# Order of back products and norms in attention groups, and the start of the top-1 part, changed

## What was changed

Six edits. In a group, the back products go from the end of TensorE's turn to just behind the scores, and VectorE's norms from behind the copy of the heads to ahead of it. On GpSimd the first fetch of w_split for expert place 0 goes from pair 12 to pair 13; the scatter of the last batch goes ahead of the fetches of the second expert's w_split, of which the second comes behind a split. That split, of chunk 3 of the first expert, moves from VectorE to GpSimd. The rows of tile 3 go to the second x_rows buffer with a semaphore of their own, and are fetched behind those of tile 2.

```diff
--- before.py
+++ after.py
@@ -292,6 +292,7 @@
         route_done = sem("route_done")
         scattered = sem("scattered")
         xrows_in = sem("xrows_in")
+        fourth_in = sem("fourth_in")
         xt_turned = sem("xt_turned")
         xt_hi = sem("xt_hi")
         xt_lo = sem("xt_lo")
@@ -343,7 +344,7 @@
         BACK_LAG = PV_LAG + 1
         MASK_MADE = 6
         SCATTER_AFTER = {2 * PAIRS + 2: (0, 0, 3), 2 * PAIRS + 3: (0, 3, QT), 3 * PAIRS: (1, 0, 3), 3 * PAIRS + 1: (1, 3, QT)}
-        HI_AFTER = {12: (0,), 14: (1, 2), 15: (3,)}
+        HI_AFTER = {13: (0,), 14: (1, 2), 15: (3,)}
         ZERO_AFTER = 2
         RAW_AFTER = NP - 3
         TURN_EARLY = GROUPS + PV_LAG - 1
@@ -430,7 +431,7 @@
             return isinstance(i, int) and i == 1
 
         def x_buffer(i):
-            return 1 if second_early(i) else 0
+            return i % 2 if isinstance(i, int) and i <= EARLY + 1 else 0
 
         def h_parts(i):
             return (hh_early, hl_early) if second_early(i) else (hh_sb, hl_sb)
@@ -656,9 +657,11 @@
             split(0, 0, 0, TOP1_ORDER[0])
             split(0, 0, 1, TOP1_ORDER[1])
             pool.wait_ge(logits_summed, B)
-            for i in range(2):
-                load_hi(1, second, i, TOP1_ORDER[i])
             scatter(B - 1)
+            load_hi(1, second, 0, TOP1_ORDER[0])
+            pool.wait_ge(split_done, 3)
+            split(0, 0, 3, TOP1_ORDER[3])
+            load_hi(1, second, 1, TOP1_ORDER[1])
             pool.wait_ge(xrows_in, 16)
             for i in range(2, CHUNKS):
                 load_hi(1, second, i, TOP1_ORDER[i])
@@ -972,7 +975,10 @@
             h_high(1)
             act.wait_ge(row_table, 1)
             load_rows(EARLY, (scattered, 16 * RT))
-            xt_high(EARLY, True)
+            fourth = x_row(EARLY + 1)
+            act.wait_ge(xt_turned, EARLY)
+            act.dma_start(xr_sb[:, x_buffer(EARLY + 1), :], xs_dram[bass.ds(fourth, P), 0:D]).then_inc(fourth_in, 16)
+            xt_high(EARLY, False)
             act.wait_ge(tile_tables, 1)
             total = tiles_total(act)
             move_aux(EARLY)
@@ -1348,6 +1354,12 @@
                     for hd in range(2):
                         for j in steps_of(i):
                             mask_scores(j, hd)
+                if i == TURN_EARLY + 1:
+                    xt_low(0)
+                for n in pairs_due(i, LOW_TILES - 1, BACK_LAG):
+                    norm(n, 0)
+                for n in pairs_due(i, QT - 1, BACK_LAG):
+                    norm(n, 1)
                 for b in batch_due(i, RANK_AT):
                     read_ranks(b)
                 if 0 <= i - PV_LAG < GROUPS:
@@ -1355,12 +1367,6 @@
                 for n in pairs_due(i, QT - 1, 2):
                     sum_den(n)
                     turn_den(n)
-                if i == TURN_EARLY + 1:
-                    xt_low(0)
-                for n in pairs_due(i, LOW_TILES - 1, BACK_LAG):
-                    norm(n, 0)
-                for n in pairs_due(i, QT - 1, BACK_LAG):
-                    norm(n, 1)
                 if i == ALIBI_AT:
                     alibi(H - 1)
                 for b in batch_due(i, 0):
@@ -1404,7 +1410,6 @@
 
             split_down(2)
             h_low(0)
-            split_down(3)
 
             first_id = past8[0:1]
             full = sel[:].rearrange("p t e -> p (t e)")[:, 0:E1 * (nt + EARLY)].rearrange("p (e t) -> p e t", e=E1)
@@ -1641,8 +1646,12 @@
             def turn_rows(i):
                 if isinstance(i, int) and i < EARLY:
                     pe.wait_ge(early_in[i], 16)
+                elif isinstance(i, int) and i == EARLY:
+                    pe.wait_ge(xrows_in, 16)
+                elif isinstance(i, int) and i == EARLY + 1:
+                    pe.wait_ge(fourth_in, 16)
                 else:
-                    pe.wait_ge(xrows_in, (i + (1 - EARLY)) * 16)
+                    pe.wait_ge(xrows_in, (i - EARLY) * 16)
                 for c in range(DC):
                     last = turn(ps[:, x_bank(i), c * P:(c + 1) * P], xr_sb[:, x_buffer(i), c * P:(c + 1) * P], ident[:])
                 last.then_inc(xt_turned, 1)
@@ -1655,6 +1664,9 @@
                         mm(ps[:, PV_BANK, 0:2 * P], ident[:], mask[:], start=True, stop=True)
                 if i < GROUPS:
                     scores(i)
+                if 0 <= i - BACK_LAG < GROUPS:
+                    for j in steps_of(i - BACK_LAG):
+                        back(j)
                 if 0 <= i - TURN_LAG < GROUPS:
                     for j in steps_of(i - TURN_LAG):
                         turn_probs(j)
@@ -1666,9 +1678,6 @@
                     for b in batch_due(i, RANK_AT):
                         pe.wait_ge(consts, CONSTS)
                         rank(b)
-                if 0 <= i - BACK_LAG < GROUPS:
-                    for j in steps_of(i - BACK_LAG):
-                        back(j)
                 if i == TURN_EARLY:
                     turn_rows(0)
 
```

## The computation

```python
# q, k, v: (4, 8, 576, 64); D = 512, F = 1024, N = 2304 tokens
scores = scale * np.matmul(q, k.transpose(0, 1, 3, 2))      # causal, window 128, ALiBi bias
attn = softmax(scores)
x = (attn @ v)  ->  (N, 512)
# top-1 mixture, 8 experts
logits = x @ w_gate; expert_idx = argmax(logits); gate_w = softmax(logits)[expert_idx]
for e in range(8):
    out[mask] = gate_w[mask, None] * (np.maximum(x[mask] @ w1[e], 0.0) @ w2[e])
# dense mixture, 4 experts
for e in range(4):
    out += p[:, e:e + 1] * (np.maximum(x @ w1[e], 0.0) @ w2[e])
```

## Where the time went without the edit

| | |
|---|---|
| time, median of 3 runs | 1184.68 us (1184.14 to 1190.28) |
| the profiled execution: its time, its span | 1185.71 us, 1183.9 us |
| PE busy | 1159.6 us (98%) |
| DVE, ACT, POOL busy | 695.2, 428.1, 779.6 us |
| chain that ended last, by engine | PE 93%, DVE 2%, DMA 2%, issue 1%, POOL 1% |

### Profiler output for the unedited kernel

The page is one execution under the profiler, slowest core; times in us unless marked ns, Lnnn a source line. Parts: engine busy times, 40 slices in busy tenths (PEclk is TensorE's granted clock), DMA queues, the critical chain, the costliest instruction groups (busy, mean ns, idle before and its releaser), DMA issues.

```text
span 1183.9 us, 19555 instructions
## 1 busy us (share of the span) xinstructions
PE 1159.6 (98%) x6626; PEld 1014.9 (86%) x6627; DVE 695.2 (59%) x1549; ACT 428.1 (36%) x908; POOL 779.6 (66%) x613
## 2 busy tenths in 40 slices
PE   8999998999999999999999999999999999999997
PEld 6887776888888889999999999999999999999996
DVE  6778782222222276666666666666666666666664
ACT  7777711211111253333333333334333333333330
POOL 5657657566666656568578776587588776666552
PEclk9999999999999999999999999999999999999999
DMA  5555779788889231312222232122222232211111
GB/s 165 157 188 189 286 245 365 277 314 317 294 323 334 111 109 37 100 63 79 80 72 72 81 116 98 52 78 77 71 72 72 89 108 71 71 52 60 67 36 54
DMA packets 44718, 162.90 MB, mean 138 GB/s; under 512 B 9568, under 2 KB 15712, under 8 KB 30304
## 3 DMA queue, kind: packets, MB, share of 16 engines
q1 hardware_dynamic: 27760, 106.64, 26.5%
q0 software_dynamic: 7520, 43.07, 9.8%
q10 hardware_dynamic: 9360, 12.17, 3.0%
HBM read 142.58 MB, written 19.36 MB: 137 GB/s over the span
## 4 chain that ended last, share of the span: by engine, by line
PE 93%; DVE 2%; DMA 2%; issue 1%; POOL 1%; POOLq 0%; ACT 0%; ACTq 0%; DVEq 0%
PE ps L1855 33%; PE ps L1798 29%; PE ps L1711 9%; PE ps L1695 8%; PE ps L1618 3%; PE ps L1601 3%; PE ps L1589 3%; PE ps L1632 2%; DMA x_rows<-x_by_expert 2%; PE ps L1722 1%; PE ps L1647 1%; PE ps L1750 0%; PE ps L1655 0%; DVE w_split L1402 0%; POOL qk_lo L585 0%
## 5 line engine op out<-in xcount | busy, mean ns | idle before, releaser
L1545 DVE SCALAR_TENSOR_TENSOR out_sums<-ps,share_token,out_sums 128x512 f32<-128x512 f32 x270 | 202.4, 750 | 131.2 <-PE ps L1855 130.1
L1798 PE MATMUL ps<-x_hi,w_hi 128*128 128x384 f32 x672 | 225.0, 335 | 1.2 <-DVE h_lo L1529 1.2
L1855 PE MATMUL ps<-w_hi,h_hi 128*128 128x512 f32 x576 | 225.2, 391 | 0.0
L1798 PE MATMUL ps<-x_lo,w_hi 128*128 128x384 f32 x672 | 225.1, 335 | 0.0
L1855 PE MATMUL ps<-w_hi,h_lo 128*128 128x512 f32 x576 | 224.9, 390 | 0.0
L1798 PE MATMUL ps<-x_hi,w_lo 128*128 128x384 f32 x672 | 224.8, 335 | 0.0
L1855 PE MATMUL ps<-w_lo,h_hi 128*128 128x512 f32 x576 | 224.7, 390 | 0.0
L757 POOL TENSOR_TENSOR w_lo<-w_raw,w_hi 128x1024 fp32r<-128x1024 f32 x48 | 115.0, 2396 | 157.1 <-ACT w_hi L1018 157.0
L639 POOL TENSOR_TENSOR w_split<-w_raw,w_split 128x2048 fp32r<-128x2048 f32 x30 | 137.8, 4601 | 62.9 <-DMA w_split<-weights 41.6
L1045 ACT ACTIVATE h_hi<-ps 128x384 fp32r<-128x384 f32 x192 | 90.5, 493 | 206.3 <-DVE ps L1514 152.2
L752 POOL TENSOR_TENSOR w_lo<-w_raw,w_hi 128x1024 fp32r<-128x1024 f32 x48 | 116.1, 2418 | 55.3 <-ACT w_hi L1029 55.2
(11 more groups left out here) (233 smaller groups left out, 1776.4 us busy)
## 6 DMA issues: line engine op xcount, KB each, us to landing
w_raw<-weights SPq DMA_DIRECT2D x80, 1024.0 KB, 4.8
w_split<-weights POOLq DMA_DIRECT2D x32, 1024.0 KB, 7.9
qk_raw<-q_k_turned SPq DMA_DIRECT2D x16, 576.0 KB, 5.1
v<-v_tiles SPq DMA_DIRECT2D x16, 320.0 KB, 3.4
y_sorted<-y ACTq DMA_DIRECT2D x20, 256.0 KB, 4.5
x_rows<-x_by_expert ACTq DMA_DIRECT2D x19, 256.0 KB, 6.1
x_by_expert<-zeros SPq DMA_DIRECT2D x16, 260.0 KB, 5.4
y_parts<-y_sorted SPq DMA_DIRECT2D x24, 128.0 KB, 4.7
```

The costliest lines, as they stand in the source:

```text
L1545: v.scalar_tensor_tensor(out=a_, in0=ps[:, 4 + t % 3, :], scalar=share_, in1=a_, op0=ALU.mult, op1=ALU.add).then_inc(acc_done, 1)
L1798: last = mm(ps[:, bank, 0:HALF_T], wt[:, w, c * P:(c + 1) * P], xt[:, c, x, :], start=(k == 0), stop=(k == 3 * KC - 1))
L1855: last = mm(ps[:, 4 + t % 3, :], ht[:, f, t * P:(t + 1) * P], wt[:, f, :], start=(k == 0), stop=(k == n - 1))
```

## Timing with the edit

Change in run time: +0.33%.

The changed kernel took 1190.18 us (median of 20 runs, 1186.53 to 1196.14), the kernel before 1186.28 us in the runs beside them (20 runs, 1184.14 to 1191.31). The ratio is 1.0033, 95% interval 1.0021 to 1.0045: 3.9 us slower. The profiled execution took 1188.61 us, its span is 1186.7 us against 1183.9 us.

A forecast was written before the change was run, and what follows sets the result against it. The prediction took TensorE, 98% busy, as the bound, so only its few gaps could be won. Its terms, -2.0 + 1.2 - 1.1 + 1.3 = -0.6 us, gave 1184.1 us, range 1180.0 to 1187.5.

The forecast's parts named there:

- The wait of pair 13 for the low part of k and q, 2.0 us, goes: Attention: TensorE's gap where pair 13's scores wait for GpSimd's low part closes with the later first weight fetch, -2.0 us.
- The order brings nothing while the loop is full: Attention's full loop: the new order inside a group gains nothing, since TensorE has no gap there to fill.
- The last turns cost about 1.2 us: End of attention, no scores left: VectorE's copy of 0.42 us and its signals are exposed about twice, +1.2 us.
- Attention as a whole, forecast as 0.8 us shorter: Attention: 2.0 us gained at pair 13 against 1.2 us lost in the last turns.
- The wait for the rows of tile 3, 1.08 us, goes, and the fetch for tile 4 keeps its own wait: Start of the top-1 part: tile 3's rows are there when wanted, -1.1 us; tile 4's fetch still starts behind tile 3's turn.
- The tables come up to 1 us earlier and the rows of tile 2 some 1.3 us later: Start of the top-1 part: tables up to 1 us earlier, yet tile 2's rows 1.3 us later, +1.3 us.
- Two weight fetches fall into the quiet stretch of the rows: Tile 2's rows, before in 4.62 us, now have weight fetches near; a rows fetch among weight fetches took 8.64 us.
- The sum: Whole kernel: -2.0 + 1.2 - 1.1 + 1.3 = -0.6 us, giving 1184.1 us, within 0.5% of before.

## Review

### Why the prediction was wrong

The prediction was 1184.1 us, 0.6 us below before, in a range of 1180.0 to 1187.5 us, and 0.89 for a difference within 0.5%. Measured were 1190.18 us against 1186.28 us, a ratio of 1.0033 (1.0021 to 1.0045): within 0.5%, but clearly slower and outside the range.

**The main cause.** Two parts of the change each make the chain of weight fetches and splits later, and together they make it later than its lead over TensorE. The new order ends attention later, and the new place of the fetches and the split makes the rows of tile 2 later, on which most of the chain waits. Together the chain is 6.2 us late, where its lead was about 3.5 us, and TensorE waits 2.5 us for weights near 345 us of the span. Where TensorE waited there, its place one tile further is each time the lateness of the chain less 3.4 us, in four profiles:

| kernel | GpSimd's split of these weights, later than before | TensorE against before, one tile further |
|---|---|---|
| whole change | 6.19 us | 2.82 us late |
| old order in the group, rest changed | 1.16 us | 2.20 us early |
| old fetches and split, rest changed | 1.83 us | 1.54 us early |
| kernel before, one split made three times | 8.42 us | 5.04 us late |

By the medians, either part taken back alone gives most of the loss back: with the old order in the group the ratio is 1.0013 (0.9998 to 1.0027), with the old fetches and split 1.0008 (0.9993 to 1.0023). Delaying this chain alone, by a split made three times on GpSimd (9.2 us), gave 1.0074 with 3.7 us of waits for weights. The chain explains 2.8 us, the difference of the two profiles, which have the same mean clock; at a mean clock of 0.997 nine executions of the changed kernel averaged 1189.6 us and five of the kernel before 1186.6 us. The rest of the 3.9 us is not placed.

One run limits this account: the new order alone, on the kernel before, took 1190.47 us, ratio 1.0044 (1.0028 to 1.0059), with no wait for weights. There the delay stays on TensorE's own path. In the whole change TensorE makes it good, and the chain of weights is what is left.

Point by point:

- *The wait of pair 13 for the low part of k and q, 2.0 us, goes.* It did, and TensorE gained 2.1 to 2.4 us at that place in each of the four kernels with the later first weight fetch. But in the three of them other than the whole change, a wait of 0.7 to 1.7 us came at pair 15, behind one of GpSimd for that pair's q and k, and with it 0.8 to 3.1 us went again. The gain is real and not all of it safe.
- *The order brings nothing while the loop is full.* By the medians nearly right: with the new order only while scores are left the kernel took 1187.29 us, ratio 1.0009 (0.9992 to 1.0026), and PE had 0.9 us of small waits there. In the profile of the changed kernel it is wrong: waits of 1.04 and 0.45 us near 102 us and the lower clock behind them cost 3.0 us.
- *The last turns cost about 1.2 us.* The mechanism was right, the size was not: three waits of 0.53 to 0.60 us instead of two, 1.9 us over the stretch (14.07 against 12.20 us). With the order alone the trace places 2.0 of its 4.4 us; the rest goes with a lower mean granted clock (0.9950 against 0.9970) whose places were not shown.
- *Attention as a whole, forecast as 0.8 us shorter.* In the profile it is 3.4 us longer. This is the first term that failed.
- *The wait for the rows of tile 3, 1.08 us, goes, and the fetch for tile 4 keeps its own wait.* The first half is right, the second wrong, and the gain was mis-sized. The wait of 1.35 us for the rows of tile 4 went too, and so did one of 1.57 us just behind it and the slower stretch that followed: the down product of tile 2 took 7.36 us before and 5.73 us after. From the turn of tile 2's rows to that of tile 5's TensorE gained 6.4 us on the kernel before, and as much with the old order or with the old fetches and split; with the split alone back on VectorE, where two waits there were left (0.38 and 1.85 us), it gained 2.1 us, with the new order alone on the kernel before 0.3 us. Why tile 4's rows no longer kept TensorE waiting was not tested.
- *The tables come up to 1 us earlier and the rows of tile 2 some 1.3 us later.* This step failed. VectorE did reach the table 1.1 us earlier, measured from the end of attention. But the prediction took no notice of what the split does to VectorE when GpSimd makes it. One table operation of VectorE waited for the split: 4.41 us instead of 0.36 us; with the split alone back on VectorE it took 0.36 us again. The rows' fetch started 6.36 us late, 2.9 us of it beyond what attention cost. The Trainium skill, "SBUF — State Buffer", section "Who interferes with whom", says that a VectorE instruction with two inputs in SBUF contends with a GpSimd instruction that reads SBUF, that the port pair the two share is an exclusive lock, and that the order of issue decides who blocks. The trace agrees: the split started first, at 170.32 us, the operation at 170.75 us, and it ended 0.24 us behind the split; so again with the old order in the group (4.44 us, ending at 171.18 us against 170.94 us).
- *Two weight fetches fall into the quiet stretch of the rows.* In the changed kernel it did no harm, its rows took 4.52 us. It is right as a risk: with the split alone back on VectorE the rows took 7.17 us to land, and with the fetches back too 4.68 us. So in the profile of the first of these two the rows were used at the very same time as in the changed kernel. Its time, 1190.87 us (ratio 1.0035), goes with a low mean clock (0.9945) as well.
- *The sum.* The step that decided the result. It added gains and losses as if all lay on TensorE's own path. On that path the forecast of -0.6 us came out nearly right, by luck: up to 213 us of the span attention cost 3.4 us instead of -0.8, the rows of tile 2 another 2.8 instead of 1.3, and the rows of tiles 3 and 4 gave 6.4 us instead of 1.1, in all -0.2 us. The delay lived on in the chain of weights, which the rows of tile 2 release, and came back 140 us later as a wait of 2.5 us that the sum has no term for. The prediction looked at PE's waits, saw none for weights, and did not ask how far ahead the weights were.

Part of the miss of the range is the base: the runs of the kernel before beside the changed one had a median of 1186.28 us, 1.6 us above the three on which the prediction stood. With the 3.9 us on top of those three, 1188.6 us, it would have missed all the same.

### What to carry to other kernels

Where one engine is nearly always busy and a stream of weights feeds it, note for each stage how far the stream is ahead at its tightest point; a delay at the start of the stream is paid there, and one on the busy engine may be made good before. A gain on the busy engine is kept only as far as the stream allows: with the old order in the group TensorE was 4.2 us early, and 2.2 us of it were left behind the wait for weights. Moving work from one engine to another frees the first only if the two do not then wait for each other, so look at what the first does during that time. When the order in a software pipeline is changed, go through the turns in which it runs empty: what the missing stages used to hide is exposed there.

### What the runs showed of the hardware

- A small VectorE operation on two SBUF inputs beside a long GpSimd subtraction showed no idle time ahead of it. Its own duration grew, from 0.36 to 4.41 us. A scan of 128x48 with two SBUF inputs near 100 us took 0.90 us in the changed kernel, beside GpSimd's making of qk_lo, and 0.26 us in the kernel before. Such a wait is in no list of waits; it shows as a duration that is too long.
- Short gaps of PE can be followed by the lower level of its clock (a granted clock of 0.50, which is 1.2 GHz). In the changed kernel PE waited 1.04 and 0.45 us near 102 us, and then (windows: length, busy us and instructions of PE, PEld, DVE, ACT, POOL, granted clock, DMA share, GB/s):

```profile
98.00:102.00 4.00, 3.30 (x44) 2.69 (x40) 3.43 (x8) 0.95 (x4) 3.66 (x6) 1.00 0.33 100
102.00:104.00 2.00, 1.20 (x13) 1.03 (x14) 1.97 (x13) 1.89 (x7) 1.84 (x4) 0.96 0.85 235
104.00:106.00 2.00, 2.00 (x8) 1.34 (x8) 1.97 (x12) 1.71 (x8) 1.34 (x3) 0.50 0.58 232
106.00:108.00 2.00, 2.00 (x20) 1.50 (x18) 0.16 (x1) 1.45 (x3) 1.43 (x2) 0.69 0.48 181
```

  In the variant with the split back on VectorE a single wait of 1.73 us at 134.56 us was followed by a mean clock of 0.61 over 136 to 140 us. In the kernel before, waits of 1.35 and 1.57 us near 198 us were followed by a clock of 0.50 from 202 to 204 us, and the wait of 1.98 us at 116.75 us by none. Over the 20 runs of the changed kernel, the three at a mean clock of 0.999 took 1188.3 us on average, the nine at 0.997 took 1189.6 us and the five at 0.994 or 0.995 took 1194.1 us. So much of the spread between executions goes with the clock; where it was low is seen only in the one that was profiled.
- A fetch of 256 KB of rows took 4.62 us in the kernel before with no weight fetch just ahead, 4.52 us in the changed kernel with one of 1 MB issued 4.0 us before it, and 7.17 us with two of 1 MB issued 5.25 us before it.
